# A new order on the Sync queue, later pair work, and value products between scores and turns

**Profiler page.** How to read it: one execution, slowest core, us unless ns; L and a number is a source line. 1 busy time by engine, 2 the same in 40 slices (tenths; PEclk the granted TensorE clock), 3 DMA queues, 4 the chain that set the end, 5 groups by cost and what they waited for, 6 DMA issues and landing times.

```text
span 864.8 us, 10770 instructions
## 1 busy us (share of the span) xinstructions
PE 788.7 (91%) x3744; PEld 663.8 (77%) x3744; DVE 357.9 (41%) x524; ACT 436.8 (51%) x795; POOL 394.9 (46%) x359
## 2 busy tenths in 40 slices
PE   3899687687969877999999999999999999999997
PEld 3788686686868855888888888888888888888886
DVE  2778575665858733222422242223222322232222
ACT  2677475575757734344544454445444444444443
POOL 3235262636445349444444444444444444444442
PEclk9899798988989998899999999999999999999999
DMA  6564746545474513333333333333333433343321
GB/s 170 124 168 105 176 109 153 115 123 132 105 175 107 143 47 116 86 96 98 98 97 98 98 89 96 91 95 95 97 98 98 147 97 94 91 121 114 93 86 49
DMA packets 50485, 94.86 MB, mean 110 GB/s; under 512 B 11136, under 2 KB 13184, under 8 KB 50432
## 3 DMA queue, kind: packets, MB, share of 16 engines
q1 hardware_dynamic: 50432, 94.18, 40.6%
HBM read 66.06 MB, written 3.24 MB: 80 GB/s over the span
## 4 chain that ended last, share of the span: by engine, by line
PE 69%; issue 12%; POOL 8%; SPq 4%; DVE 3%; DMA 2%; ACT 2%; ACTq 0%; POOLq 0%; DVEq 0%
PE ring L750 31%; PE ring L774 8%; PE ring L772 7%; PE trans L772 7%; PE trans L774 7%; PE out_acc L733 3%; POOL even L336 2%; DMA y_qk<-lo 2%; POOL lo L302 2%; POOL rest L341 1%; PE ring L702 1%; PE trans L714 1%; DVE neg_max L578 1%; PE ring L703 1%; PE out_acc L689 1%
## 5 line engine op out<-in xcount | busy, mean ns | idle before, releaser
L366 POOL TENSOR_TENSOR wo_lo<-w_raw,wo_hi 128x512 fp32r<-128x512 f32 x96 | 124.1, 1293 | 283.7 <-ACT wo_hi L497 283.7
L750 PE MATMUL ring<-x_hi,wi_hi 128*128 128x512 f32 x384 | 153.3, 399 | 6.3 <-POOL wi_lo L361 6.3
L750 PE MATMUL ring<-x_lo,wi_hi 128*128 128x512 f32 x384 | 152.9, 398 | 0.0
L750 PE MATMUL ring<-x_hi,wi_lo 128*128 128x512 f32 x384 | 152.8, 398 | 0.0
L504 ACT ACTIVATE act_raw<-ring 128x512 f32<-128x512 f32 x96 | 57.4, 598 | 149.9 <-PE ring L750 149.9
L578 DVE TENSOR_REDUCE neg_max<-ring 128x1 f32<-128x768 f32 x96 | 91.4, 952 | 91.4 <-PE ring L703 91.1
L361 POOL TENSOR_TENSOR wi_lo<-w_raw,wi_hi 128x512 fp32r<-128x512 f32 x96 | 124.5, 1297 | 4.5 <-ACT wi_hi L491 4.5
L456 ACT ACTIVATE probs<-ring,neg_max 128x768 f32<-128x768 f32 x96 | 86.7, 903 | 73.7 <-DVE neg_max L578 72.5
L733 PE MATMUL out_acc<-pt_hi,v_two 128*128 128x390 f32 x192 | 74.9, 390 | 41.2 <-ACT odd L479 34.7
L639 DVE SCALAR_TENSOR_TENSOR act_raw<-act_raw,s_col 128x512 f32<-128x512 f32 x48 | 38.7, 807 | 149.2 <-ACT act_raw L504 149.2
L642 DVE SCALAR_TENSOR_TENSOR act_raw<-act_raw,ring 128x512 f32<-128x512 f32 x48 | 33.0, 688 | 161.1 <-ACT act_raw L504 161.1
(11 more groups left out here) (85 smaller groups left out, 1367.6 us busy)
## 6 DMA issues: line engine op xcount, KB each, us to landing
w_raw<-in_w_in SPq DMA_DIRECT2D x96, 256.0 KB, 2.8
w_raw<-in_w_out SPq DMA_DIRECT2D x96, 256.0 KB, 2.6
raw<-in_qk SPq DMA_DIRECT2D x16, 384.0 KB, 4.5
x_qk<-hi SPq DMA_DIRECT2D x32, 192.0 KB, 3.9
y_qk<-hi SPq DMA_DIRECT2D x32, 192.0 KB, 4.5
y_qk<-lo SPq DMA_DIRECT2D x32, 192.0 KB, 5.2
inv_rows<-inv_dram SPq DMA_DIRECT2D x16, 384.0 KB, 4.2
v_raw<-in_v SPq DMA_DIRECT2D x16, 192.0 KB, 4.0
```

What stands on the lines that cost most here:

```text
L366: g.tensor_tensor(wo_lo[u % 2][:], w_raw[:, (2 * u + 1) % RW], words(wo_hi[u % 2][:]), ALU.subtract).then_inc(wo_lo_done, 1)
L750: m = mm(hid[u % 2], a[u % 2][:, w], c[:, x], start=n == 0, stop=n == 3 * KT - 1)
```

**Timings so far.**

| what | value |
|---|---|
| median of 3 runs | 865.97 us (864.78 to 869.26) |
| the profiled execution | 866.7 us, span 864.8 us |
| TensorE matmul, busy | 788.7 us (91%) |
| ScalarE, busy | 436.8 us (51%) |
| GpSimd, busy | 394.9 us (46%) |
| VectorE, busy | 357.9 us (41%) |
| chain that ended last | TensorE 69%, issue 12%, GpSimd 8%, Sync queue 4% |

**Task.**

```python
q_bucket = np.sum((np.einsum('bhsd,dk->bhsk', q, proj) > 0) * powers, axis=-1)
k_bucket = np.sum((np.einsum('bhsd,dk->bhsk', k, proj) > 0) * powers, axis=-1)
scores = scale * np.matmul(q, k.transpose(0, 1, 3, 2))
scores = np.where(q_bucket[..., :, None] == k_bucket[..., None, :], scores, -1e9)
attn = np.exp(scores - np.max(scores, axis=-1, keepdims=True))
attn = attn / (np.sum(attn, axis=-1, keepdims=True) + 1e-09)
x = np.matmul(attn, v)                       # then heads side by side, 1536 x 512
h = np.maximum(x @ w_in1, 0.0)
x = (s * (h * h) + b) @ w_out1               # first net
h = x @ w_in2
out = (h * np.clip(h + 3.0, 0.0, 6.0) / 6.0) @ w_out2   # second net
```

**Modification.** On the Sync queue `spread_inverses` is cut in two: `store_inverses(h - 1)` and, one head later than before, `spread_inverses(h - 2)`; `place_bits` stands ahead of both and of `bring_together`. On GpSimd the pair's operations move by one or more steps, and those of the last two pairs are put between weight units up to the eighth. On ScalarE and VectorE some operations change steps. On TensorE the value products stand ahead of the turns in a step, and the first two units of the nets stand one step or two earlier.

```diff
--- before.py
+++ after.py
@@ -214,9 +214,11 @@
                 sp.dma_start(words(x[rows, 0]), words(bits[0:2 * BITS])).then_inc(placed, 16)
                 sp.dma_start(words(x[rows, 1]), words(bits[KROW:ZR])).then_inc(placed, 16)
 
-            def spread_inverses(h):
+            def store_inverses(h):
                 sp.wait_ge(inv_done, h + 1)
                 sp.dma_start(inv_dram[h].rearrange("w (p t) -> p w t", t=QT), inv[:, h]).then_inc(inv_stored, 16)
+
+            def spread_inverses(h):
                 sp.wait_ge(inv_stored, h * 16 + 16)
                 if h >= 2:
                     sp.wait_ge(mean_done, h // 2)
@@ -265,19 +267,24 @@
                 if h + 1 < NH:
                     load_v(h + 1)
                     place(h + 1)
+                if h + 1 < NH:
+                    place_bits(h + 1)
                 if h >= 2:
                     bring_together(h - 2)
-                if h + 1 < NH:
-                    place_bits(h + 1)
+                    spread_inverses(h - 2)
                 if h >= 1:
-                    spread_inverses(h - 1)
+                    store_inverses(h - 1)
                 if h >= NH - 4 and 2 * (h - NH + 4) < RW:
                     for q in range(2):
                         load_weights((h - NH + 4) * 2 + q)
             bring_together(NH - 2)
+            spread_inverses(NH - 2)
+            store_inverses(NH - 1)
+            for q in range(RW, RW + 4):
+                load_weights(q)
+            bring_together(NH - 1)
             spread_inverses(NH - 1)
-            bring_together(NH - 1)
-            for q in range(RW, 2 * NUNIT):
+            for q in range(RW + 4, 2 * NUNIT):
                 load_weights(q)
                 blk, at = divmod(q - RW - 2 - 2 * NBLK * NF, 2 * NF)
                 if blk >= 1 and at == 0:
@@ -393,46 +400,59 @@
             scale_queries(2)
             for i in range(NU):
                 h, t = divmod(i, QT)
+                pair = (h - 4) // 2
                 if t == 0 and h and h + 2 < NH:
                     scale_queries(h + 2)
                 if t == 0 and h % 2 == 0 and h >= 4:
-                    add_mean((h - 4) // 2)
+                    normalise(pair)
+                if t == 1 and h % 2 == 0 and h >= 4:
+                    mean_of_values(pair)
                 if t == 1 and h:
                     flags(h - 1)
                     inverses(h - 1)
                 if t == 2 and h % 2 == 0 and h >= 4:
-                    x_low((h - 4) // 2)
-                if t == 3 and h + 2 < NH:
+                    add_mean(pair)
+                if t == 4 and h + 2 < NH:
                     split_low(h + 2)
-                if t == 3 and h % 2 and h >= 3:
+                if t == 5:
+                    values_low(h)
+                if t == 5 and h % 2 == 0 and h >= 4:
+                    x_low(pair)
+                if t == 5 and h % 2 and h >= 3:
                     add_rest((h - 3) // 2)
-                if t == 4:
-                    values_low(h)
-                if t == 5 and h % 2 and h >= 3:
-                    normalise((h - 3) // 2)
-                    mean_of_values((h - 3) // 2)
+                if i == NU - 6:
+                    wi_low(0)
                 if i == NU - 4:
-                    wi_low(0)
-                if i == NU - 2:
                     wo_low(0)
-            add_mean(NH // 2 - 2)
+            pair = NH // 2 - 2
             wi_low(1)
             flags(NH - 1)
             inverses(NH - 1)
+            normalise(pair)
             wo_low(1)
-            x_low(NH // 2 - 2)
+            mean_of_values(pair)
             wi_low(2)
+            add_mean(pair)
             wo_low(2)
             wi_low(3)
-            add_rest(NH // 2 - 1)
-            normalise(NH // 2 - 1)
-            mean_of_values(NH // 2 - 1)
             wo_low(3)
-            add_mean(NH // 2 - 1)
+            x_low(pair)
             wi_low(4)
+            add_rest(pair + 1)
             wo_low(4)
-            x_low(NH // 2 - 1)
-            for u in range(5, NUNIT):
+            wi_low(5)
+            normalise(pair + 1)
+            wo_low(5)
+            wi_low(6)
+            mean_of_values(pair + 1)
+            add_mean(pair + 1)
+            wo_low(6)
+            wi_low(7)
+            wo_low(7)
+            wi_low(8)
+            wo_low(8)
+            x_low(pair + 1)
+            for u in range(9, NUNIT):
                 wi_low(u)
                 wo_low(u)
 
@@ -530,35 +550,42 @@
 
             split_high(0)
             split_high(1)
-            for i in range(NU + QT):
+            for i in range(NU + LAG):
                 h, t = divmod(i, QT)
                 if t == 3 and h:
                     read_first_half(h - 1)
                 if i < NU:
                     exponential(i)
-                if LAG <= i < NU + LAG:
+                if i >= LAG:
                     for n in groups_of(i - LAG):
                         turned_high(n)
-                if t == (2 if h else 4) and h + 2 < NH:
+                if t == (3 if h else 4) and h + 2 < NH:
                     split_high(h + 2)
-                if t == 3 and h < NH:
+                if t == 4:
                     values_high(h)
-                if t == 1 and h % 2 == 0 and 4 <= h <= NH:
+                if t == 4 and h % 2 == 0 and 4 <= h:
                     x_high((h - 4) // 2)
+                if i == NU - 7:
+                    wi_high(0)
                 if i == NU - 5:
-                    wi_high(0)
-                if i == NU - 3:
                     wo_high(0)
+                if i == NU - 2:
+                    wi_high(1)
             act.wait_ge(sb_loaded, 32)
-            for u in range(NUNIT):
+            hidden(0)
+            read_first_half(NH - 1)
+            wo_high(1)
+            for u in range(1, NUNIT):
                 if u + 1 < NUNIT:
                     wi_high(u + 1)
                 hidden(u)
-                if u % NF == 0 and u:
+                if u % NF == 0:
                     read_acc(u // NF - 1)
                 if u + 1 < NUNIT:
                     wo_high(u + 1)
                 if u == 3:
+                    x_high(NH // 2 - 2)
+                if u == 7:
                     x_high(NH // 2 - 1)
             read_acc(2 * NBLK - 1)
 
@@ -612,7 +639,7 @@
             dve.wait_ge(consts_done, 9)
             hash_bits(0, 0)
             hash_bits(0, 1)
-            for i in range(NU + QT):
+            for i in range(NU + LAG + 1):
                 h, t = divmod(i, QT)
                 if i in (3, 4):
                     hash_bits(1, i - 3)
@@ -624,7 +651,7 @@
                     read_second_half(h - 1)
                 if i < NU:
                     row_max(i)
-                if LAG < i <= NU + LAG:
+                if i > LAG:
                     for n in groups_of(i - LAG - 1):
                         turned_low(n)
                 if t == 2 and h:
@@ -670,6 +697,8 @@
 
             for u in range(NUNIT):
                 hidden(u)
+                if u == 0:
+                    read_second_half(NH - 1)
                 if u % NF == 0 and u:
                     read_acc(u // NF - 1)
             read_acc(2 * NBLK - 1)
@@ -785,9 +814,6 @@
                 if i < NU:
                     scores(i)
                 j = i - LAG
-                if 0 <= j < NU:
-                    for n in groups_of(j):
-                        turn(n)
                 if i in (2, 3):
                     hash_products(1, i - 2)
                 if t == 5 and h + 2 < NH:
@@ -797,11 +823,15 @@
                 n = j - VLAG
                 if n >= 0 and n % QT < 4:
                     value_products(n // QT, n % QT)
-                if i == NU + 1:
-                    pe.wait_ge(exp_done, NU)
+                if 0 <= j < NU:
+                    for n in groups_of(j):
+                        turn(n)
+                if i == NU:
+                    pe.wait_ge(exp_done, NU - 1)
                     first(0)
-                if i == NU + LAG:
+                if i == NU + 2:
                     first(1)
+            pe.wait_ge(exp_done, NU)
             pe.wait_ge(pt_lo_done, NH * GROUPS)
             second(0)
             for u in range(2, NUNIT):
```

**Estimate beforehand.** Attention was taken as paced by waits between engines, not by TensorE's work, and the later net stage as TensorE bound. Sum: 866.0 - 34.7 + 2 - 8 = 825.3 us, with the clock 823; range 808 to 843.

**Outcome.** The kernel now needs 2.4% less time.

The changed kernel takes 846.43 us (846.05 to 847.43, 4 runs) against 867.62 us for the kernel before on the same chip: a ratio of 0.9761, 95% interval 0.9727 to 0.9794. It is 21 us faster, where about 43 us were forecast. The profiled execution has a span of 845.6 us, 19.2 us less than before.

A forecast was written before the change was run, and what follows sets the result against it.

The forecast's parts named there:

- That the stalled heads hang on the queue: Attention, Sync queue: stores of split parts stand behind a broadcast waiting for GpSimd's means, 53.3 us in 6 waits.
- The stall's size, 34.7 us: Attention: TensorE's 6 waits for ScalarE's read of the first half of the values, 34.7 us, go nearly whole.
- the clock some 2 us of its own: Granted clock, 0.91 in the stretch with the stall, may give a little more: 823 instead of 825.3 us.
- about 2 us given back where the value products now stand directly behind the scores: Attention, TensorE: value products directly behind the scores wait for ScalarE's read, adding about 2 us.
- The join with the nets, 8 us: Join: TensorE idle 9.2 of 36 us; spreading the last pair's GpSimd work and an earlier first unit save 8 us.
- The way that was named as the strongest to a slower kernel: GpSimd's in-order wait for an inverse delays accumulator reads every pair and stalls the join: about 872 us; slower 0.04.

**Why the prediction was right in its direction and wrong in its size.**

The changed kernel took 846.4 us instead of 867.6 (ratio 0.976). The forecast was 823 us. The main cause of the gain is the new order of the Sync queue: with that alone, in the kernel before, the time was 824.7 us against 866.8. The main cause why no more than 21 us came of the whole change is TensorE's new order within a step, the turns (transposes of the probabilities) behind the hash and value products: with the turns put back ahead of both, and the rest of the change kept, the time was 811.8 us. The length of a head below is the time from its first exponential to the next head's first.

**That the stalled heads hang on the queue: right.** The forecast said that the placing of the split queries and keys stood behind a broadcast that waited for GpSimd's means, so that ScalarE's split, its read of the accumulator and TensorE behind it all came late. In the kernel before, five heads had such a stall and took 22.7 to 24.8 us, where others took 15.44. With the queue's order alone those five went to 15.60 us, and TensorE's wait for ScalarE's read of the value sums of odd heads, 34.0 us between 60 and 260 us, left the list. The Trainium skill, page "DMA: Bandwidth & Descriptors", section "Anatomy of one DMA — SWDGE (gpsimd) path", says that the DMA engines wait on no semaphore and that the wait is made by the sequencer that issues; the trace agrees, for in the changed kernel the first weight load behind a wait of 24.4 us for a sum that it doesn't use was issued at 306.33 us, and with the load put ahead of that wait it was issued at 279.87.

**The stall's size, 34.7 us: a little small.** The queue alone brought the last exponential from 304.77 to 264.14 us, 40.6 us. The wait that was read counts only TensorE's own records; the distance of the exponentials counts the whole head. Around the end of a stall the clock was low as well: in the kernel before, the granted clock was 0.50 from 133 to 137 us, and with the queue's order alone it was 1.00 in the whole stretch from 105 to 143.7 us. The forecast gave the clock some 2 us of its own. How much of the 6 us is the clock was not taken apart.

**The step that failed: "about 2 us given back where the value products now stand directly behind the scores".** It cost 33.6 us (last exponential at 286.61 us in the changed kernel, 253.02 with the turns put back). Two things were missed. First, the forecast named one wait, that for ScalarE's read (9.6 us between 60 and 260 us of the changed kernel), and not the larger one for VectorE's hash bits (16.3 us there), and it gave the turns held up behind them no price. What a wait holds up is the turns behind it, and from them hang ScalarE's high copy, VectorE's low copy, the next bits and the next value products: a loop that starts later in every head. TensorE's timeline of the changed kernel in the second step of head 4 (start, time, instruction, and in brackets the idle time ahead of it with what ended it) shows it:

```profile
89.17 0.42 PE L762 MATMUL out_acc<-pt_hi,v_two 128*128 128x390 f32 x1 [1.35 <-DVE bits L600]
...
90.34 1.03 PE L743 MATMUL trans<-ident,probs 128*128 128x128 f32 x8
...
91.13 0.42 PE L731 MATMUL ring<-x_qk 76*128 76x384 f32 x1
```

The turns need nothing of the bits, and yet they start at 90.34 us, 2.5 us after TensorE fell idle at 87.82 (89.17 less 1.35): behind the wait and the six products after it. With the turns put back, the same step of a head (here head 5) reads

```profile
94.71 1.25 PE L743 MATMUL trans<-ident,probs 128*128 128x128 f32 x8
...
96.10 0.42 PE L762 MATMUL out_acc<-pt_hi,v_two 128*128 128x390 f32 x1
```

and the turns fill the time in which VectorE makes the bits: the value products follow them with no wait for the bits. The Trainium skill, page "TensorE: Matmul & The Clock Gate", section "Step-by-step: what each phase is for", says that matmuls stay in program order and only weight loads are pulled ahead; the trace agrees, the turns' matmuls start at 90.34 us, behind the last of the six value products. Second, the diff also moved the turns behind the hash products, which the forecast passed over; that is 0.65 us of the 2.33 us per head (the time was 821.7 us with the turns behind the hash products but ahead of the value products). Value products that wait for nothing cost nothing there: with only the two of a head's four parts that have no wait ahead of the turns, and the hash products too, the time was 822.0 us, the same. So the price lies with the two parts that wait. That it is their waits alone, and not also their own time in those steps, is likely but not shown.

**The other moves, which had no term of their own in the sum: better than forecast.** With the turns put back, a head takes 14.70 us, with the queue's order alone about 15.5. The later split on ScalarE and the moves on GpSimd and VectorE together brought the last exponential another 11.1 us forward (264.14 to 253.02). Which of them did was not taken apart.

**The join with the nets, 8 us: 1.0 us.** The forecast read 9.2 us of idle TensorE and expected a better mixture of GpSimd's work to fill it. The time from the last exponential to the end went only from 560.0 to 559.0 us. The weight loads that follow the six issued in attention stand, as they did before the change, behind a move on the queue that waits for GpSimd's sum of the seventh pair (number 6, counted from 0), and the new mixture made that sum 12 us later, counted from the last exponential (15.6 us after it instead of 3.3). So the first of these loads came 19.7 us after the last exponential, as late as before (19.5 us), and ScalarE waited 8.3 us for a weight tile. With four loads ahead of that move the time was 839.3 us, and the stretch 550.7 us, 9.3 us less than in the kernel before. The gain of 8 us was thus there to be had, but was held back by the fault that the change removed in attention and left standing here: a ready transfer behind one that waits. On TensorE the start of the nets moved less than the description of the change says: the first unit stands one step earlier, the second in the same step as before (`NU + 2`, as `LAG` is 2).

**The sum.** Forecast: 34.7 less 2 in attention, and 8 at the join, 40.7 us. Measured in the profiled executions, the parts added in this order: 40.6 by the queue and 11.1 by the other moves, less 33.6 by TensorE's order, makes 18.1 (18.2 by the last exponential), and 1.0 at the join. The way that was named as the strongest to a slower kernel, GpSimd waiting in its own order with the pair work behind it, did not happen in attention: the waits for the odd sums fell to 0.8 us each. At the join something near it did, as GpSimd's later sum held up the queue. The granted clock, as forecast, did rise to 1.00 in attention.

**What to carry to other kernels.**

In an engine that runs in order, a wait costs what stands behind it and did not need it. Before moving an operation ahead of another, list its waits, and see how much later than the other's they end; an operation from which a loop through several engines hangs goes ahead of all that may wait. Here the products without a wait could stand on either side of it. The same holds for a transfer queue, at the joins of stages above all: what is ready there (weights for the next stage) goes ahead of what waits for the last one's sums.

Judge such a change by the distance from one step to the next in a regular stretch, not by the sum of the waits alone: here heads without a stall went from 15.44 to 17.04 us, and this was hidden in the total, and partly in the stalls of the kernel before (the same order cost 18.8 us there, and 33.6 us once the stalls were gone and the other moves were made).

**What the runs showed of the hardware.**

The granted clock followed the stalls in these traces. In the kernel before, the stretch of 38.7 us with one stall of 6.8 us has a mean grant of 0.91, and two others (66.5 to 105 us with a stall of 6.8 us, 143.7 to 182 us with one of 7.8) have 0.87; in the changed kernel it is 1.00, although TensorE was idle in small pieces for 17% of that stretch (32.00 of 38.70 us busy). So TensorE lost clock here with few long gaps, and not with the many short ones, the longest of 1.4 us. The stretch with the stall cut finer, in the kernel before (TensorE fell idle at 128.08 us and went on at 134.85), shows the fall during the gap and the return after it:

```profile
129.00:131.00 2.00, 0.00 (x0) 0.00 (x0) 0.00 (x0) 0.00 (x0) 0.19 (x1) 1.00 1.02 223
131.00:133.00 2.00, 0.00 (x0) 0.00 (x0) 0.00 (x0) 0.00 (x0) 0.00 (x0) 0.76 0.88 170
133.00:135.00 2.00, 0.15 (x1) 0.18 (x2) 0.00 (x0) 1.52 (x3) 0.60 (x1) 0.50 0.04 11
...
139.00:141.00 2.00, 2.00 (x15) 1.96 (x13) 2.00 (x5) 1.48 (x3) 0.00 (x0) 1.00 0.46 127
```
